# One contraction depth for all Fourier matmuls, and two turns of queries at other places of a step

### Which function is being tuned?

```python
def _attn_ref(q, k, v, w_phi):             # q, k, v: (4, 8, 576, 64); w_phi: (64, 128)
    def phi(x):
        proj = np.einsum('bhsd,df->bhsf', x, w_phi)
        proj = proj - np.max(np.abs(proj), axis=-1, keepdims=True)
        return np.concatenate([np.exp(proj), np.exp(-proj)], axis=-1)
    q_p, k_p = phi(q), phi(k)
    kv = np.einsum('bhsf,bhsd->bhfd', k_p, v)
    num = np.einsum('bhsf,bhfd->bhsd', q_p, kv)
    den = np.einsum('bhsf,bhf->bhs', q_p, np.sum(k_p, axis=2))[..., None] + 1e-06
    return num / den

def _moe_ref(x, w_ch1, w_ch2):             # x: (4, 576, 512); w_ch1: (512, 2048)
    mixed = np.real(np.fft.fft(np.fft.fft(x, axis=1), axis=2))
    u = x + mixed
    un = (u - mean(u)) / np.sqrt(var(u) + 1e-06)
    return u + np.maximum(un @ w_ch1, 0.0) @ w_ch2

def _moe2_ref(x, ...):                     # a token MLP (256 wide), then a channel MLP (1536 wide)
```

### Which lines change?

- In the sums over the positions the first tile is contracted over all 128 rows, with the rows beyond 32 or 33 zero in both operands, instead of over 32 or 33.
- The middle channel lay alone in row 0 of its tile, rounded part in `ab_hi` and rest in `ab_lo`, and took two matmuls of one row. Now its rest is put in row 32 of the tile of `ab_hi`, the tile's other rows are zeroed once, the table has the alternating signs in rows 0 and 32, and one matmul over 128 rows takes both parts.
- The turn of the first queries stands ahead of the first unit instead of behind it, and the third turn directly behind the products of keys and values instead of behind the unit that follows.

```diff
+        nc.vector.memset(ab_hi[:, 2, :].bitcast(F32), 0.0).then_inc(ab_cleared, 1)      # vector(), at its start
...
     def pe_over_s(...):
         for t in range(FRONT):
-            deep = 128 if t else ROWS[2] + (1 if cosine else 0)
             col = slice(base + step * t, base + step * t + n)
-            last = passes(out, fold_hi[0:deep, k, t, first:first + rows], fold_lo[0:deep, k, t, first:first + rows],
-                          table_hi[0:deep, col], table_lo[0:deep, col], t == 0, t == FRONT - 1)
+            last = passes(out, fold_hi[:, k, t, first:first + rows], fold_lo[:, k, t, first:first + rows],
+                          table_hi[:, col], table_lo[:, col], t == 0, t == FRONT - 1)
...
     def pe_cosines(...):
-        for c in range(3):
-            k = 128 if c < 2 else 1
-            col = slice(TDC + FREQ * c, TDC + FREQ * c + FREQ) if c < 2 else slice(TALT, TALT + FREQ)
-            last = passes(out_bank[0:rows, 0:FREQ], ab_hi[0:k, c, cols], ab_lo[0:k, c, cols], table_hi[0:k, col],
-                          table_lo[0:k, col] if c < 2 else None, c == 0, c == 2)
+        for c in range(2):
+            col = slice(TDC + FREQ * c, TDC + FREQ * c + FREQ)
+            passes(out, ab_hi[:, c, cols], ab_lo[:, c, cols], table_hi[:, col], table_lo[:, col], c == 0, False)
+        last = nc.tensor.matmul(out, ab_hi[:, 2, cols], table_hi[:, TALT:TALT + FREQ], start=False, stop=True)
...
     def pe_step(pe, k):
         for s in range(5):
+            if k >= 0 and s == 0:
+                pe_turn(pe, p, 0)
             if following < PAIRS:
                 pe_project(pe, Pair(following), s)
             for b, i in pieces_in(k, s):
                 pe_piece(pe, b, i)
             if k >= 0:
-                if s == 0:
-                    pe_turn(pe, p, 0)
                 if s == 2:
                     pe_turn(pe, p, 1)
                     pe_kv(pe, p)
+                    pe_turn(pe, p, 2)
                 if s == 3:
-                    pe_turn(pe, p, 2)
...
     def act_piece(...):
+            if at_ == 2 and b == 0:
+                act.wait_ge(ab_cleared, 1)
...
     def dve_piece(...):
-            nc.vector.tensor_tensor(ab_lo[0:rows, at_, 0:n], four_bank(b, i)[0:rows, 0:n], ab_hi[0:rows, at_, 0:n],
+            low = ab_hi[LOW_ROW:LOW_ROW + 1, 2, 0:n] if at_ == 2 else ab_lo[:, at_, 0:n]
+            nc.vector.tensor_tensor(low, four_bank(b, i)[0:rows, 0:n], ab_hi[0:rows, at_, 0:n],
                                     ALU.subtract).then_inc(s_split, 1)
...
-    table[0, TALT:TALT + D // 2 + 1] = (-1.0) ** kd
+    table[0:64:32, TALT:TALT + D // 2 + 1] = (-1.0) ** kd
```

More of the change, by code:

```diff
@@ L140, in front @@
     x_cleared = sem("x_cleared")
+    ab_cleared = sem("ab_cleared")
     k_loaded = [sem("k_loaded0"), sem("k_loaded1")]
@@ L187, in front @@
     TAIL = S - 512
+    LOW_ROW = 32
     FIRST = {KA: 0, KB: 256, REST: 512, QA: 512 + 2 * TAIL, QB: 768 + 2 * TAIL}
@@ L342, in passes @@
         nc.tensor.matmul(out, lhs_hi, rhs_hi, start=start, stop=False)
-        if rhs_lo is not None:
-            nc.tensor.matmul(out, lhs_hi, rhs_lo, start=False, stop=False)
+        nc.tensor.matmul(out, lhs_hi, rhs_lo, start=False, stop=False)
         return nc.tensor.matmul(out, lhs_lo, rhs_hi, start=False, stop=stop)
@@ L380, in pe_cosines @@
         cols = slice(128 * m, 128 * m + rows)
-        for c in range(3):
-            k = 128 if c < 2 else 1
-            col = slice(TDC + FREQ * c, TDC + FREQ * c + FREQ) if c < 2 else slice(TALT, TALT + FREQ)
-            last = passes(out_bank[0:rows, 0:FREQ], ab_hi[0:k, c, cols], ab_lo[0:k, c, cols], table_hi[0:k, col],
-                          table_lo[0:k, col] if c < 2 else None, c == 0, c == 2)
+        out = out_bank[0:rows, 0:FREQ]
+        for c in range(2):
+            col = slice(TDC + FREQ * c, TDC + FREQ * c + FREQ)
+            passes(out, ab_hi[:, c, cols], ab_lo[:, c, cols], table_hi[:, col], table_lo[:, col], c == 0, False)
+        last = nc.tensor.matmul(out, ab_hi[:, 2, cols], table_hi[:, TALT:TALT + FREQ], start=False, stop=True)
         last.then_inc(d_done, 1)
```

### What did one profiled run look like?

One profiled execution on the slowest core, in us unless ns is written; L12 is line 12 of the kernel. 1 busy time (PEld: TensorE's weight loads), 2 busy tenths in 40 slices (PEclk: granted clock), 3 DMA queues, 4 the chain that ended last, 5 costly groups with the idle time before them and its releaser, 6 DMA issues.

```text
span 1008.9 us, 17341 instructions
## 1 busy us (share of the span) xinstructions
PE 993.0 (98%) x7299; PEld 881.8 (87%) x7299; DVE 379.5 (38%) x746; ACT 289.8 (29%) x577; POOL 186.8 (19%) x161
## 2 busy tenths in 40 slices
PE   7989999999999999999999999999999999999998
PEld 5988989878899999999899999768999899999897
DVE  5897878862331321322313213463121212121211
ACT  5865756554411111111111112252111111111110
POOL 4554555269800000000000000045000000000000
PEclk9999999999999999999999999999999999999999
DMA  6322231434400010010010200685010000000000
GB/s 207 95 84 65 76 121 52 135 116 152 152 33 31 1 63 1 1 62 0 16 46 0 83 20 1 198 302 198 1 46 18 34 30 32 31 31 31 19 13 32
DMA packets 47854, 66.29 MB, mean 66 GB/s; under 512 B 22640, under 2 KB 23600, under 8 KB 47664
## 3 DMA queue, kind: packets, MB, share of 16 engines
q1 hardware_dynamic: 46064, 59.10, 17.9%
q10 hardware_dynamic: 1728, 6.29, 1.7%
HBM read 46.51 MB, written 18.87 MB: 65 GB/s over the span
## 4 chain that ended last, share of the span: by engine, by line
PE 89%; DVE 5%; POOL 4%; issue 1%; ACT 1%; DMA 0%; SPq 0%; DVEq 0%; POOLq 0%; ACTq 0%
PE mlp_hid L1028 11%; PE mlp_y L1043 11%; PE mlp_hid L1030 11%; PE mlp_y L1044 11%; PE mlp_hid L1029 11%; PE mlp_y L1042 11%; PE kv L317 3%; PE num L331 2%; PE proj L288 2%; PE four L342 2%; POOL mlp_w_lo L990 1%; PE mlp_turn_in L1013 1%; PE proj L290 1%; PE proj L289 1%; DVE pm L621 1%; DVE absmax L613 1%
## 5 line engine op out<-in xcount | busy, mean ns | idle before, releaser
L1146 DVE SCALAR_TENSOR_TENSOR mlp_h_lo<-mlp_hid,mlp_h_hi 128x384 fp32r<-128x384 f32 x168 | 93.7, 558 | 465.7 <-ACT mlp_h_hi L1078 465.7
L1028 PE MATMUL mlp_hid<-mlp_ut_hi,mlp_w_hi 128*128 128x384 f32 x672 | 229.4, 341 | 1.2 <-POOL mlp_w_lo L990 0.5
L1078 ACT ACTIVATE mlp_h_hi<-mlp_hid 128x384 fp32r<-128x384 f32 x168 | 82.7, 492 | 505.5 <-PE mlp_hid L1030 505.5
L1030 PE MATMUL mlp_hid<-mlp_ut_hi,mlp_w_lo 128*128 128x384 f32 x672 | 226.5, 337 | 0.0
L1029 PE MATMUL mlp_hid<-mlp_ut_lo,mlp_w_hi 128*128 128x384 f32 x672 | 225.4, 335 | 0.0
L1044 PE MATMUL mlp_y<-mlp_w_hi,mlp_h_lo 128*128 128x512 f32 x504 | 199.4, 396 | 0.0
L1043 PE MATMUL mlp_y<-mlp_w_lo,mlp_h_hi 128*128 128x512 f32 x504 | 198.9, 395 | 0.0
L1042 PE MATMUL mlp_y<-mlp_w_hi,mlp_h_hi 128*128 128x512 f32 x504 | 197.1, 391 | 0.4 <-DVE mlp_h_lo L1146 0.2
L990 POOL TENSOR_TENSOR mlp_w_lo<-mlp_w_raw,mlp_w_hi 128x1024 fp32r<-128x1024 f32 x26 | 61.7, 2390 | 403.3 <-DVE tok_x_lo L1381 380.8
L1028 PEld LDWEIGHTS mlp_hid<-mlp_ut_hi,mlp_w_hi 128*128 128x128 f32 x672 | 126.3, 188 | 7.7 <-DVE mlp_ut_lo L1132 1.3
L1029 PEld LDWEIGHTS mlp_hid<-mlp_ut_lo,mlp_w_hi 128*128 128x128 f32 x672 | 126.3, 188 | 5.3
(11 more groups left out here) (127 smaller groups left out, 1099.8 us busy)
## 6 DMA issues: line engine op xcount, KB each, us to landing
mlp_u<-u_scratch SPq DMA_DIRECT2D x12, 768.0 KB, 4.5
mlp_w_raw<-in_w_mlp SPq DMA_DIRECT2D x14, 512.0 KB, 4.5
mlp_w_raw<-in_w_mlp ACTq DMA_DIRECT2D x12, 512.0 KB, 4.9
v<-in_v SPq DMA_DIRECT2D x16, 320.0 KB, 3.6
qk<-in_kT SPq DMA_DIRECT2D x16, 288.0 KB, 4.0
qk<-in_qT SPq DMA_DIRECT2D x16, 288.0 KB, 4.0
u_scratch<-x_all SPq DMA_DIRECT2D x4, 1024.0 KB, 4.8
x_scratch<-mlp_u SPq DMA_DIRECT2D x5, 768.0 KB, 3.6
```

The lines of the kernel that those rows point to most:

```text
L1028: nc.tensor.matmul(out, w_hi[:, j, col], hi, start=(c == 0), stop=False)
L1030: last = nc.tensor.matmul(out, w_lo[:, nf - 1 - j, col], hi, start=False, stop=(c == DC - 1))
L1078: nc.scalar.activation(h_hi[:, j % 2, :], hid[j % 2][:, 0:BT], ACT.Relu).then_inc(h_rounded, 1)
L1146: nc.vector.scalar_tensor_tensor(out=h_lo[:, j % 2, :], in0=hid[j % 2][:, 0:BT], scalar=0.0, in1=h_hi[:, j % 2, :], op0=ALU.max, op1=ALU.s ...
```

### What were the times without the change?

| | |
|---|---|
| median of three runs | 1012.19 us (1010.32 to 1013.43) |
| the profiled execution | 1010.74 us, with a span of 1008.9 us |
| TensorE matmuls | busy 993.0 us (98%), 7299 instructions |
| VectorE | busy 379.5 us (38%) |
| ScalarE | busy 289.8 us (29%) |
| GpSimd | busy 186.8 us (19%) |
| chain of work that ended last | TensorE 89%, VectorE 5%, GpSimd 4% |
| granted TensorE clock | 1.0 of full speed |

### What was predicted before the run?

TensorE was taken to bound the kernel where the change acts; sums 7.0, cosine pieces 4.0 and turns 1.7 made 12.7 us, nine tenths 11.4, less 0.7 back: 10.7 us less, 1001.5 us, range 998 to 1006.5.

### What happened to the run time?

The kernel now needs 0.69% less time.

The changed kernel took 1004.94 us (median of 4 runs, 1004.27 to 1005.93) against 1012.15 us before: a ratio of 0.9931, 95% interval 0.9913 to 0.9949, or 7.2 us less. A second set of five runs beside other kernels gave 1005.23 us, ratio 0.9925 (0.9912 to 0.9939).

A forecast was written before the change was run, and what follows sets the result against it.

The forecast's parts named there:

- the term of the depths: Fourier pieces: full-depth contractions save 7.0 us over twenty position sums and 4.0 us over twelve cosine pieces.
- the term of the turns: Projections behind four transposes: two breaks go in each of 16 steps, about 2.6 us, counted as 1.7 us.
- TensorE bounds the steps with Fourier pieces: Stretch of the Fourier pieces: TensorE is the limit, busy 31.00 of 31.00 us, VectorE 22.37.
- The price of a break: Fourier matmuls: going to 32 rows and back costs about 0.35 us per sum; a cosine piece saves 0.33 us.
- Savings in the last batch come back in part: Last batch beside the MLP: GpSimd's weight splits may show; with VectorE's extra clearing at the start, 0.7 us back.
- the strongest way to the other side: Each of 16 steps: VectorE's first unit about 0.36 us later, pieces' savings lost, 1018 us; slower by over 0.3%: 0.03.

### Why was the prediction right, and which term of it failed?

The forecast was 10.7 us less, 1001.5 us; measured were 7.2 us less, 1004.94, inside its range of 998 to 1006.5. That it lies inside is owed to the width of the range: the term of the depths came out, the term of the turns had the wrong sign.

**The main cause.** One contraction depth for all Fourier matmuls removes the breaks in TensorE's stream in steps that TensorE leads. With the depths alone changed and the turns left where they were, the kernel took 1002.77 us, 9.1 us less than before. The sums over the positions alone brought 5.9 us, the middle channel alone 3.1. Moving the turns as well took about 2 us of this away again.

**TensorE bounds the steps with Fourier pieces: right for the first two batches.** The forecast took this from TensorE being busy for 31.00 of 31.00 us there. Between the products of keys and values of pair 5 and of pair 7, a stretch with nine of a batch's eleven pieces, the kernel went from 30.55 to 28.10 us with the depths alone. That is 2.45 us, where four sums at 0.35, one sum with a single column of weights at 0.18 and two cosine pieces at 0.40 us would give 2.38. For the third batch it was right in part: from pair 14 to 15 only 0.39 us arrived of the 1.21 that the same pieces saved from pair 6 to 7. TensorE now waited there for ScalarE's exponentials of the turned queries, as this line with the depths alone shows; before the change it did not wait:

```profile
196.50 0.66 PE L305 MATMUL pt<-mlp_ident,pm 128*128 128x128 f32 x4 [0.85 <-ACT eq L484]
```

**The price of a break: nearly right in sum, too coarse in its parts.** The forecast had 0.35 us for each of twenty sums (7.0) and 0.33 for each of twelve cosine pieces (4.0), nine tenths of it to land and 0.7 to come back: 9.2 us. The depths alone measured 9.1. So close a match is in part luck. Among executions with the same mean clock of 0.998 the difference was 8.8 us (1011.63 and 1002.87), at a clock of 1.0 it was 8.0. The sums were priced too high (by the parts below 16 at 0.35 and 4 at 0.18, or 6.3 us), the cosine pieces too low (about 0.42 for each of eight and 0.3 for each of four). Of the 2.75 us that this makes for a batch, the traces show 2.8 and 2.7 in the first two batches, 1.9 in the third and 1.2 in the last. VectorE's clearing of one more tile at the start cost nothing that can be seen: the first products of keys and values started at 19.03 us in one kernel that has it, and at 19.54 before the change, both at a clock of 1.0.

The price is that of changing between 1, 32, 33 or 64 rows and the full depth. A change costs 0.09 us on the matmul behind it and 0.10 more on the second with 128 columns of weights; with one column it costs the 0.09 alone. A short tile of 96 rows showed no break and took 1002.94 us, a tile of 64 rows showed every break and took 1008.96 us. The Trainium skill's page "TensorEngine Tiling (Array Packing)" says under "Key Properties" that changing the tiling mode drains TensorE, and its "Available Configurations" lists 32, 64 and 128 rows; the breaks in the trace stand where these two would put them, though no run shows that a drain is what fills them. Its page "TensorE: Matmul & The Clock Gate" says under "LDWEIGHTS" that a load takes time by its columns and not by its depth; the second part of the break, 0.10 us with 128 columns and nothing with one, fits that. So do the loads themselves in the trace with a 64-row tile: with 128 columns they took 183 to 187 ns over 64 rows and 187 to 189 over 128, with one column 76 to 83 ns. That the exposed 0.10 us is the load is still not shown.

**Savings in the last batch come back in part: right, and seen.** The stretch of the last batch went from 26.50 to 24.90 us, but from the first MLP matmul to the end only 1.2 us were gained. TensorE's wait for GpSimd's split of MLP weights went from 0.5 to 1.0 us. Ordering the sums so that none waits for a bank shortened the stretch by a further 0.26 us and the time to the end by nothing.

**The turns: wrong, in sign.** The forecast counted two removed breaks of 0.08 us in each of 16 steps, 1.7 us less after a deduction. With only the turns moved the kernel took 1013.30 us, 1.4 us more than before (ratio 1.0013, 1.0004 to 1.0022). It is not the clock: at a mean clock of 0.998 it took 1013.26 us (eight executions) against 1011.63 (nineteen). Two things were missed:
- Each moved turn removes one break and leaves the other. A projection behind transposes starts 0.21 us ahead of the next in either order. What goes is the break behind the products (`num`, whose weights have 64 columns), where the first projection had been 0.22 us ahead of the next, and the four transposes that now stand there take 0.41 us instead of 0.36. In the steps with pieces, which TensorE leads, that was still a gain: 0.04 and 0.06 us with the first turn moved, 0.18 and 0.09 with both (14.34 to 14.16 us and 13.76 to 13.67), close to the 0.16 that the forecast had for a step. But these are six steps and not 16.
- The turn ahead of the first unit (the first of the five parts in which the next pair is projected) delays VectorE. The third unit uses the bank of the first, and TensorE waited 0.34 us for it; nine waits of this kind stand in the trace with the moved turns, six of them of 0.34 us, and two waits for VectorE in the one without. Steps without pieces near the start went from 9.6 to 9.94 us.

The dearest steps were those from pair 7 to 8 and from 11 to 12, 11.77 us against 11.21 with the turns left where they were. The wait for VectorE comes together there with one ahead of `num`, which only runs with the depths changed and the third turn moved show, and whose cause the trace does not tell:

```profile
106.97 2.08 PE L333 MATMUL num<-kvs,eq 128*64 128x65 f32 x64 [0.21 <-issue]
...
111.28 0.39 PE L290 MATMUL proj<-wphi_hi,qk_hi 128*128 128x256 f32 x1 [0.34 <-DVE pm L623]
```

By the traces of the changed kernel and of the one with the depths alone, the moved turns lost 1.0 us up to pair 3, 0.2 from pair 4 to 5, 1.1 in these two steps and 0.25 behind the last pair, and won back 0.7 in the steps with pieces: 1.9 us in all, as much as the two kernels differ at a mean clock of 0.998 (1004.76 and 1002.87 us).

The second point is the mechanism that the forecast named as the strongest way to the other side: VectorE's first unit later by four transposes, 0.36 us in each of 16 steps. It was right in its size per step, and wrong in taking that all 16 steps would pay and that the pieces' savings would vanish with it. Steps with pieces have slack on VectorE and got shorter; of the steps without, those that VectorE leads by its own work didn't change (from pair 12 to 13, where the chain of waits before the change runs through VectorE from 163.5 to 172.4 us, 9.93 and 9.94 us). The timeline before the change could have told how little slack there was:

```profile
36.89 0.42 DVE L621 TENSOR_TENSOR pm<-proj,absmax 128x256 f32<-128x256 f32 x1
...
37.37 0.39 PE L288 MATMUL proj<-wphi_hi,qk_hi 128*128 128x256 f32 x1
```

The third unit starts at 37.37 us, 0.06 us after VectorE has read its bank, and the change puts 0.41 us ahead of it.

The main miss is therefore this term: -1.5 us forecast (nine tenths of 1.7), about +2 us in the changed kernel (1004.94 against 1002.77 without the moved turns). That makes 3.5 to 3.7 us, the whole gap between 10.7 and 7.2.

### What carries over to other kernels?

A contraction over few rows between full ones was not cheap on TensorE: two changes cost about 0.35 us here, nearly three full matmuls' worth, and padding with zero rows to 96 or 128 cost nothing and saved them. Savings of two edits add up only where the same engine leads after both: here they did in the steps of the first two batches, and not in the last batch, where either alone already brought all but 0.1 us of what both together brought. Price a moved instruction by both breaks, the one that goes and the one that comes, only in the steps that its engine leads, and by what the engine behind it gets later. Where two banks alternate, the unit that pays is the one that reuses the bank, two units on.

### What did the runs show of the hardware that had not been expected?

- 96 rows ran as full depth, 64 rows as short. The starts of the matmuls are 0.13 us apart through a 96-row tile, and up to 0.24 us apart around a 64-row one.
- The granted clock fell at about 60 us in some runs, with either order of turns. This is the stretch in which TensorE waits for the fold of three pairs (clock is the third number from the end), in the changed kernel, then in the one with only the middle channel changed:

```profile
57.00:60.00 3.00, 1.46 (x11) 1.28 (x12) 2.83 (x6) 1.04 (x2) 2.84 (x4) 1.00 0.03 13
60.00:63.00 3.00, 3.00 (x17) 2.67 (x17) 2.36 (x5) 0.81 (x4) 2.17 (x2) 0.50 0.00 0
```

```profile
57.00:60.00 3.00, 1.99 (x10) 1.95 (x11) 2.83 (x6) 0.39 (x1) 2.84 (x4) 0.72 0.03 6
60.00:63.00 3.00, 3.00 (x35) 2.83 (x35) 2.02 (x4) 1.79 (x6) 1.87 (x2) 0.71 0.00 0
```

  A granted clock of 0.50 is the lower of the two levels, 1.2 GHz, and in the two kernels TensorE had been busy for 1.46 and 1.99 of the 3.00 us in the row where it fell or just ahead of it. That alone does not tell it: with the sums alone changed TensorE was busy for 1.29 us of the same stretch, with the depths changed and the first turn moved for 0.98, and the clock stayed at 1.00. The step from pair 3 to 4 took 13.05 to 13.35 us in the seven profiles with the fall and 12.08 to 12.37 in the six without. Some profiles show a second fall in the first 20 us, as the changed kernel's (0.66 from 17 to 20 us).

  Over the whole run, the kernel before took 1010.23 and 1010.64 us at a mean clock of 1.0, and 1013.24 to 1013.44 at 0.995. That is as large as the effect of the turns, so kernels this close need several runs each, compared at the same mean clock: at 0.998 the medians are 1011.63 us before, 1013.26 with the turns alone moved, 1004.76 changed and 1002.87 with the depths alone. That the moved turns bring the fall about, as had been suspected from the changed kernel's profile, was not borne out: it came with the old order too. Whether they make it more frequent stays open.
